# Experts' first rows in a fixed order of passes, and the up product as two column groups side by side

**Profiler page.** The page is one execution under the profiler, slowest core; times in us unless marked ns, Lnnn a source line. Parts: engine busy times, 40 slices in busy tenths (PEclk is TensorE's granted clock), DMA queues, the critical chain, the costliest instruction groups (busy, mean ns, idle before and its releaser), DMA issues.

```text
span 528.5 us, 9308 instructions
## 1 busy us (share of the span) xinstructions
PE 505.3 (96%) x3352; PEld 440.4 (83%) x3352; DVE 306.2 (58%) x580; ACT 241.7 (46%) x435; POOL 130.0 (25%) x168
## 2 busy tenths in 40 slices
PE   5899988799999999999999999999999999999995
PEld 4787768789999999999888888888888888888884
DVE  2887887567776777767645344363443545534431
ACT  1334543567576675666733343343433434334220
POOL 2987632032250532514470000030000003000002
PEclk9999999899999999999999999999999999999999
DMA  7999543753746647557364332233322226200002
GB/s 244 385 275 356 182 150 134 295 193 154 269 173 252 221 162 273 195 192 266 91 143 93 120 119 80 81 139 128 131 81 79 79 92 224 84 0 1 1 1 79
DMA packets 15917, 82.17 MB, mean 155 GB/s; under 512 B 3262, under 2 KB 3646, under 8 KB 7440
## 3 DMA queue, kind: packets, MB, share of 16 engines
q1 hardware_dynamic: 12240, 75.02, 40.8%
q0 software_dynamic: 2832, 6.64, 3.4%
q10 hardware_dynamic: 816, 0.12, 0.2%
HBM read 76.72 MB, written 6.30 MB: 157 GB/s over the span
## 4 chain that ended last, share of the span: by engine, by line
PE 86%; DVE 5%; issue 3%; DMA 3%; POOL 1%; ACT 1%; POOLq 0%; SPq 0%; ACTq 0%; DVEq 0%
PE up_ps L1147 13%; PE up_ps L1148 13%; PE up_ps L1149 13%; PE acc_ps L1154 10%; PE acc_ps L1148 8%; PE acc_ps L1147 8%; PE acc_ps L1149 8%; PE acc_ps L1155 5%; DMA rows<-token_rows,pick 2%; PE y_ps L992 1%; PE tp_ps L1139 1%; PE y_ps L1017 1%; DMA tile_in<-qkv 1%; PE sc_ps L978 1%; PE x_ps L1027 1%
## 5 line engine op out<-in xcount | busy, mean ns | idle before, releaser
L783 DVE TENSOR_TENSOR w_lo<-stage,w_hi 128x1024 fp32r<-128x1024 f32 x110 | 138.1, 1260 | 1.3 <-ACT w_hi L577 1.3
L577 ACT CAST w_hi<-stage 128x1024 fp32r<-128x1024 f32 x112 | 115.8, 1041 | 8.9 <-DMA stage<-experts 8.9
L954 DVE TENSOR_TENSOR act_out<-up_ps,act_out 128x512 f32<-128x512 f32 x48 | 33.2, 692 | 138.6 <-ACT act_out L661 138.6
L661 ACT ACTIVATE act_out<-up_ps 128x512 f32<-128x512 f32 x48 | 28.8, 600 | 154.8 <-PE up_ps L1149 154.8
L1154 PE MATMUL acc_ps<-h_two,w_hi 128*128 128x432 f32 x256 | 83.4, 378 | 0.0
L1147 PE MATMUL up_ps<-mid_hi,w_lo 128*128 128x512 f32 x192 | 75.8, 395 | 0.3 <-DVE h_two L959 0.3
L1149 PE MATMUL up_ps<-mid_hi,w_hi 128*128 128x512 f32 x192 | 75.7, 394 | 0.0
L1148 PE MATMUL up_ps<-mid_lo,w_hi 128*128 128x512 f32 x192 | 75.7, 394 | 0.0
L1148 PE MATMUL acc_ps<-w_lo,h_two 128*128 128x512 f32 x192 | 75.2, 392 | 0.0
L1147 PE MATMUL acc_ps<-w_hi,h_two 128*128 128x512 f32 x192 | 74.9, 390 | 0.0
L1149 PE MATMUL acc_ps<-w_hi,h_two 128*128 128x512 f32 x192 | 74.7, 389 | 0.0
(11 more groups left out here) (151 smaller groups left out, 738.9 us busy)
## 6 DMA issues: line engine op xcount, KB each, us to landing
stage<-experts SPq DMA_DIRECT2D x32, 1024.0 KB, 4.9
stage<-dense SPq DMA_DIRECT2D x24, 1024.0 KB, 4.8
tile_in<-qkv SPq DMA_DIRECT2D x7, 1024.0 KB, 8.4
stage<-qkv SPq DMA_DIRECT2D x3, 1024.0 KB, 9.5
token_rows<-x_wt SPq DMA_DIRECT2D x12, 256.0 KB, 6.1
tile_in<-qkv SPq DMA_DIRECT2D x4, 512.0 KB, 5.1
rows<-token_rows,pick POOLq DMA_INDIRECT x18, 5.5
out_sb<-decay SPq DMA_DIRECT2D x1, 256.0 KB, 5.1
```

The lines of the kernel that those rows point to most:

```text
L577: nc.scalar.copy(w_hi[:, ring, :, :], src).then_inc(hi_done, 1)
L661: nc.scalar.activation(act_out[:, g % 2, :], up_ps[:, g % 2, :], ACT.Sigmoid).then_inc(sig_done, 1)
L783: nc.vector.tensor_tensor(w_lo[:, ring, :, :], src, w_hi[:, ring, :, :].bitcast(F32), ALU.subtract).then_inc(lo_done, 1)
L954: nc.vector.tensor_tensor(act_out[:, g % 2, :], up_ps[:, g % 2, :], act_out[:, g % 2, :], ALU.mult).then_inc(silu_done, 1)
```

**Old kernel.**

- median of 3 runs: 531.14 us (530.6 to 532.25)
- the profiled execution's own time: 530.55 us
- its span in the profile: 528.5 us
- TensorE (PE) busy: 505.3 us, 96%
- VectorE (DVE) busy: 306.2 us, 58%
- ScalarE (ACT) busy: 241.7 us, 46%
- GpSimd (POOL) busy: 130.0 us, 25%
- DVE, split of weights, L783: 138.1 us in 110
- POOL, cross sums of the passes, L516: 25.7 us in 16

**Task.**

```python
# attention with decay: 2 x 8 heads, 768 positions, head_dim 64
state = gamma[None, :, None, None] * state + np.einsum('bhd,bhe->bhde', k[:, :, t], v[:, :, t])
y[:, :, t] = scale * np.einsum('bhd,bhde->bhe', q[:, :, t], state)
x = y.transpose(0, 2, 1, 3).reshape(1536, 512)
# experts: 8, each token goes to its best one, at most 384 tokens per expert
expert_idx = np.argmax(x @ w_gate, axis=1)
h = np.maximum(np.einsum('ecd,edf->ecf', disp, w1), 0.0)      # w1: 8 x 512 x 1024
y = np.einsum('ecf,efd->ecd', h, w2)                          # w2: 8 x 1024 x 512
out[i] = gate_w[i] * y[expert_idx[i], pos[i]]
# dense: 1536 tokens, 512 -> 2048 -> 512
h = x @ w_in
return (h * sigmoid(h)) @ w_out
```

**Modification.** Passes 0 to 7 take the first 256 rows of experts 0 to 7 in that order; only further rows (up to 5 more passes) are placed by the table. The loads of expert 1 and the gather for pass 1 stand ahead of the wait for the table. In the up product, the high weights meet high and low x in one matmul of 2 x 216 columns, and the low weights meet high x in one of 216. ScalarE copies the second half of the bank to SBUF, VectorE adds it to the first, and the ReLU and its low part read that sum. The sum of a pass's remainder and its cross terms (mid_lo) moves from GpSimd to VectorE, into the next pass. Splits of weights are issued in halves. In the first pass the table is computed in step 3 and the sorting in step 4 (before: 1 and 2), and x is split ahead of the ids.

The core of the diff, without the arithmetic of the table:

```diff
@@ -390,14 +398,17 @@
             sp.wait_ge(y_done, TILES)
             load_unit(3, experts[0, 3, :, :])
             store_rows(TILES - 1)
+            for u in range(UNITS):
+                sp.wait_ge(lo_done, 2 * u + 2)
+                load_unit(u, experts[1, u, :, :])
             sp.wait_ge(table_done, 1)
-            n_pass = sp.value_load(passes[0:1, 0:1], min_val=EXPERTS, max_val=PASSES - 1)
-            n_more = sp.value_load(passes[0:1, 1:2], min_val=EXPERTS - 1, max_val=PASSES - 2)
-            with sp.Fori(0, n_more) as p0:
-                p = p0 + 1
+            n_rest = sp.value_load(passes[0:1, 3:4], min_val=EXPERTS - 2, max_val=MOST - 2)
+            n_more = sp.value_load(passes[0:1, 1:2], min_val=EXPERTS - 1, max_val=MOST - 1)
+            with sp.Fori(0, n_rest) as p0:
+                p = p0 + 2
                 e = sp.value_load(table[0:1, bass.ds(p, 1), 0], min_val=0, max_val=EXPERTS - 1)
                 for u in range(UNITS):
-                    sp.wait_ge(lo_done, STEPS1 * p0 + 2 * u + 2)
+                    sp.wait_ge(lo_done, STEPS1 * (p0 + 1) + 2 * u + 2)
                     expert_units(u, e)
             with sp.Fori(0, BLOCKS) as b:
                 for u in range(STEPS2 // 2):
@@ -497,24 +508,22 @@
                 mark_places(t)
             for i in range(4):
                 pool.wait_ge(rows_out[i], 16 * len(range(i, TILES, 4)))
-            pool.wait_ge(class_done, 1)
-            n_pass = pool.value_load(passes[0:1, 0:1], min_val=EXPERTS, max_val=PASSES - 1)
             pool.sem_inc(mid_done, 2 + 2 * LATER)
-            with pool.Fori(0, n_pass) as p:
-                pool.wait_ge(table_done, 1)
+            pool.wait_ge(id_table_done, 1)
+            pool.wait_ge(half_done, 2)
+            nc.gpsimd.tensor_copy(pick[:], id_table[:, TILES:TILES + WIDE // PART]).then_inc(pick_copied, 1)
+            pool.wait_ge(pick_copied, 1)
+            gather_rows(token_rows, pick, last_row)
+            pool.wait_ge(table_done, 1)
+            n_more = pool.value_load(passes[0:1, 1:2], min_val=EXPERTS - 1, max_val=MOST - 1)
+            with pool.Fori(0, n_more) as p0:
+                p = p0 + 1
                 at = pool.value_load(table[0:1, bass.ds(p + 1, 1), 1], min_val=0, max_val=PLACES)
-                pool.wait_ge(id_table_done, 1)
                 pool.wait_ge(half_done, 2 * p + 2)
                 nc.gpsimd.tensor_copy(pick[:], id_table[:, bass.ds(at, WIDE // PART)]).then_inc(pick_copied, 1)
                 pool.wait_ge(pick_copied, p + 1)
                 pool.sem_inc(gather_turn, 1)
                 gather_rows(token_rows, pick, last_row)
-                col = pool.value_load(table[0:1, bass.ds(p, 1), 2], min_val=0, max_val=TOKENS)
-                for i in range(2):
-                    ds = slice(2 * i, 2 * i + 2)
-                    pool.wait_ge(acc_read, 4 * p + 2 * i + 6)
-                    nc.gpsimd.tensor_tensor(mid_lo[:, ds, bass.ds(col, WIDE)], rest[:, ds, :], acc_cross[:, ds, :],
-                                            ALU.add).then_inc(mid_done, 1)
 
             pool.wait_ge(compact_done, 1)
             for t in range(TILES):
...
@@ -617,25 +626,36 @@
             with act.Fori(0, n_pass) as p:
                 for f in range(STEPS1):
 
+                    def cross():
+                        act.wait_ge(up_done, STEPS1 * p + f + 1)
+                        nc.scalar.copy(act_out[:, f % 2, 0:WIDE], up_ps[:, f % 2, WIDE:2 * WIDE]).then_inc(cross_done, 1)
+
                     def hidden():
-                        act.wait_ge(up_done, STEPS1 * p + f + 1)
-                        nc.scalar.activation(h_two[:, f % HBUF, 0, 0:WIDE], up_ps[:, f % 2, 0:WIDE], ACT.Relu
+                        act.wait_ge(sum_done, STEPS1 * p + f + 1)
+                        nc.scalar.activation(h_two[:, f % HBUF, 0, 0:WIDE], act_out[:, f % 2, WIDE:2 * WIDE], ACT.Relu
                                              ).then_inc(h_hi_done, 1)
 
-                    def next_piece(g):
-
-
-                        split_hi(g, 16 * (p + 1) if g < RING else 16 * (p + 2))
-
+                    def next_piece(g, halves=(0, 1)):
+
+                        src, ring, u = piece(g)
+                        act.wait_ge(stage_in[u], 16 * (p + 1) if g < RING else 16 * (p + 2))
+                        for half in halves:
+                            last = nc.scalar.copy(w_hi[:, ring, half, :], src[:, half, :])
+                        if half == 1:
+                            last.then_inc(hi_done, 1)
+
+                    cross()
+                    if f < STEPS1 - 1:
+                        next_piece(f + AHEAD, (0,))
                     hidden()
                     if f < STEPS1 - 1:
-                        next_piece(f + AHEAD)
+                        next_piece(f + AHEAD, (1,))
                     if f == STEPS1 - 2:
                         next_piece(f + AHEAD + 1)
                     if f == STEPS1 - 1:
                         copy_xT(p + 1, 0)
                         copy_xT(p + 1, 1)
-                    if f == 3:
+                    if f == STEPS1 - 2:
                         act.wait_ge(table_done, 1)
                         col = act.value_load(table[0:1, bass.ds(p, 1), 2], min_val=0, max_val=TOKENS)
 
...
@@ -784,9 +806,12 @@
                                         ).then_inc(lo_done, 1)
 
             def split_half(slot, half):
+                split_part(slot, slot + 1, half)
+
+            def split_part(slot, n, half):
 
                 src, ring, u = piece(slot)
-                dve.wait_ge(hi_done, slot + 1)
+                dve.wait_ge(hi_done, n)
                 last = nc.vector.tensor_tensor(w_lo[:, ring, half, :], src[:, half, :],
                                                w_hi[:, ring, half, :].bitcast(F32), ALU.subtract)
                 if half == 1:
...
@@ -902,28 +937,46 @@
                                         x_two[:, 2 * i:2 * i + 2, 0, :].bitcast(F32), ALU.subtract
                                         ).then_inc(xT_lo_done, 1)
 
-            fill_ids()
             split_xT(0, 0)
             split_xT(0, 1)
+            fill_ids()
             split_half(1, 1)
             split_lo(2, 3)
 
+            def add_cross(p, col):
+
+                for i in range(2):
+                    ds = slice(2 * i, 2 * i + 2)
+                    dve.wait_ge(acc_read, 4 * p + 2 * i + 6)
+                    dve.wait_ge(mid_hi_done, 4 * p + 2 * i + 2)
+                    nc.vector.tensor_tensor(mid_lo[:, ds, bass.ds(col, WIDE)], rest[:, ds, :], acc_cross[:, ds, :],
+                                            ALU.add).then_inc(mid_done, 1)
+
             def expert_pass(p, between):
                 for f in range(STEPS1):
+                    dve.wait_ge(cross_done, STEPS1 * p + f + 1)
+                    nc.vector.tensor_tensor(act_out[:, f % 2, WIDE:2 * WIDE], up_ps[:, f % 2, 0:WIDE],
+                                            act_out[:, f % 2, 0:WIDE], ALU.add).then_inc(sum_done, 1)
+                    if f < STEPS1 - 1:
+                        split_part(f + LO_AHEAD, STEPS1 * p + f + LO_AHEAD + 1, 0)
                     dve.wait_ge(h_hi_done, STEPS1 * p + f + 1)
-                    nc.vector.scalar_tensor_tensor(h_two[:, f % HBUF, 1, 0:WIDE], up_ps[:, f % 2, 0:WIDE], 0.0,
+                    nc.vector.scalar_tensor_tensor(h_two[:, f % HBUF, 1, 0:WIDE], act_out[:, f % 2, WIDE:2 * WIDE], 0.0,
                                                    h_two[:, f % HBUF, 0, 0:WIDE].bitcast(F32), ALU.max, ALU.subtract
                                                    ).then_inc(h_lo_done, 1)
                     if f < STEPS1 - 1:
-                        split_lo(f + LO_AHEAD, STEPS1 * p + f + LO_AHEAD + 1)
+                        split_part(f + LO_AHEAD, STEPS1 * p + f + LO_AHEAD + 1, 1)
                     if f == STEPS1 - 2:
                         split_lo(f + LO_AHEAD + 1, STEPS1 * p + f + LO_AHEAD + 2)
                     if f < len(between):
                         between[f]()
+                    if f == LO_AHEAD and not between:
+                        add_cross(p - 1, last_col)
                     if f == STEPS1 - 1:
                         split_xT(p + 1, 0)
                         split_xT(p + 1, 1)
-                    if f == 3 and not between:
+                    if f == 1 and not between:
+                        last_col = dve.value_load(table[0:1, bass.ds(p - 1, 1), 2], min_val=0, max_val=TOKENS)
+                    if f == STEPS1 - 3 and not between:
                         col = dve.value_load(table[0:1, bass.ds(p, 1), 2], min_val=0, max_val=TOKENS)
                 for c in range(DC):
                     dve.wait_ge(mid_done, 2 * (p + LATER) + c // 2 + 1)
@@ -932,11 +985,12 @@
                     nc.vector.tensor_tensor(rest[:, c, :], acc_ps[:, c, 0:WIDE], done.bitcast(F32), ALU.subtract
                                             ).then_inc(acc_read, 1)
 
```

(98 more changed lines are left out.)

**Effect.** Run time stayed within half a per cent, down by 0.32%.

| | before | after |
|---|---|---|
| median of 17 runs | 530.33 us (528.72 to 532.25) | 528.62 us (525.5 to 531.3) |
| the profiled execution's own time | 530.55 us | 529.42 us |
| its span | 528.5 us | 527.6 us |

The ratio of the times is 0.9968, 95% interval 0.9954 to 0.9982: 1.7 us faster by the medians, where 11 us were forecast.

A forecast was written before the change was run, and what follows sets the result against it. The prediction took TensorE to bound the kernel around the change, almost never idle in the expert passes apart from the first. It summed 531.1 - 6.8 - 6.5 - 0.7 + 3 = 520.1 us and forecast 520 us, range 515.5 to 526.

The forecast's parts named there:

- the dense stage should not change: Dense stage, after the expert passes: the prediction expected no change there and counted no term for it.
- The up product: Expert passes: four matmuls fewer with the same columns save 0.107 us per step, 6.8 us over 64 steps.
- New waits of 0.4 us a pass: Expert passes, VectorE busy nearly 20 of 20.5 us, last hidden block alternating ScalarE and VectorE: 3 us lost in all.
- The first pass: First expert pass: gather and second expert's loads no longer wait for the table; 6.5 us won of some 8.6.
- The earlier start from splitting x ahead of the ids: Before the first pass: copying x ahead of the ids starts that pass perhaps 0.7 us earlier.
- The way to a slower kernel: Expert passes: VectorE becomes the limit, a pass grows to 23 us, time about 535 us; chance of slower 0.03.

**Why the prediction was wrong.**

The forecast was 520 us, with 515.5 to 526 us as the range; the change gave 528.62 us against 530.33 us before.

The main cause of the small gain is a transfer that the change moved. The prediction said that the dense stage should not change, and of GpSimd it counted only that its cross sums go away. But those sums had held GpSimd until the last pass's accumulators were read. Freed of them, it went on to scatter the sorted ids to HBM at 224.6 us, during the last expert pass, in place of 259.8 us. The three loads of dense weights issued beside it, at 230, 234 and 239 us, took 14.6, 14.5 and 16.3 us to land in place of 4.8. ScalarE waited 4.4 us for the weights, and behind that wait stood the ReLUs of the last pass's hidden blocks. TensorE stood idle 5.2 us up to 265 us, against 0.35 us before, and the granted clock was 0.86 and then 0.79 of full speed, worth some 3.4 us by an estimate (12 x 0.14 + 8 x 0.21). From a common point in the last pass to the end, 8.0 us were lost. With the scatter put back behind the last pass, and nothing else changed, the loads, issued at the same times, landed in 4.8 us and the kernel took 519.82 us: 8.8 us less than the change as it was made, and inside the range of the forecast. That this is so near to 520 us is in part luck: as the steps below show, the first pass gave less than was counted, and waits that were counted didn't come.

On small transfers the Trainium skill says, in DMA: Bandwidth & Descriptors, section Specifications, that below 512 bytes a DMA doesn't reach line rate and is done as a read-modify-write. On the rate the trace agrees: eight of the scatter's instructions, 4 KB, took 1.2% of sixteen engines' 15.8 us, some 1.3 GB/s for an engine, against 22 GB/s for the loads without them (both are estimates from the shares). No run here shows how the writes are done. The loss was not in the writes' own 1.2%, but in the packets of the loads, which took 89.3% of the engines' time for 2.09 MB, against 68.0% for 3.80 MB without the scatter.

The steps, one by one:

- The up product, forecast at 6.8 us from the distances of matmuls: right in kind and nearly in size. A steady pass went from 21.43 to 20.66 us, 0.77 us, which is 6.2 us over eight passes. Four matmuls fewer per step with the same columns are worth 0.1 us.
- New waits of 0.4 us a pass, 3 us in all, as VectorE comes near its limit: wrong, by 3 us in the safe direction. VectorE was indeed busy 20.70 of 22 us, but TensorE had no wait from 106 to 218 us. By the program, the splits run three steps ahead and the two up banks let a sum be late; no run tests which of these mattered.
- The first pass, forecast at 6.5 us won out of 8.6 us lost because neither the gather nor the loads would wait for the table: wrong. They no longer do, and TensorE's wait for the gather is gone. But from the first up product to the transposes of the second pass it took 41.2 us, where steady passes would have taken 34.3; before it was 44.3 against 35.8. The excess fell only from 8.5 to 6.9 us, so 1.7 us were won. VectorE took the gather's place as the limit: the table (3.3 us), the sorting (2.0 us) and the eight new sums are all in that pass, its chain runs from 76.5 to 99.3 us, and TensorE waited for it 3.7 us in all. The lower clock, which the prediction put down to the wait for the gather, came back behind a wait of 1.8 us for VectorE: 0.81 of full speed over 96 to 105 us in both kernels, some 1.7 us (an estimate, 9 x 0.19). Two runs show that VectorE is the limit. With the late scatter and the sorting moved to the dense stage the kernel took 518.24 us, 1.6 us less than with the late scatter alone. With the late scatter and the old up product in place of the new one the first pass was 3.3 us shorter, so that the whole kernel (522.32 us) lost only 2.5 us and not 6.2. In both, TensorE's clock stayed at 1.00 over 96 to 105 us.
- The earlier start from splitting x ahead of the ids, forecast at 0.7 us: the first up product began at 74.8 in place of 76.1 us, 1.2 us. But its second half then waited 0.67 us for the second half of x, and the next up product began at 77.44 us, against 77.51 before. The 1.2 us were thus used up at once and are part of the 6.9 us of excess.

Up to the transposes in the last pass the new kernel gained 8.95 us: 1.2 at the start, 1.7 in the first pass and 6.0 from the product. Less the 8.0 us behind them, that is 0.9 us, as the spans of the two profiles say (528.5 and 527.6 us). The prediction's sum missed by the 8.0 us at the step to the dense stage, which it didn't contain, by 4.3 us in the first pass and its start (2.9 us in place of 7.2) and by 0.7 us in the product; the waits that didn't come gave back 3.

The way to a slower kernel that the prediction named, VectorE as the limit of every pass, didn't come about. The danger was on the queue that it hadn't looked at, and the trace of the kernel before had a sign of it: of the dense loads issued beside its scatter, one took 15.5 us to land (issued at 267.8 us), where TensorE had no need of it yet.

**What to carry to other kernels.**

Before work is taken off an engine, read on in its program: whatever stood behind that work will now run earlier, and if it is a transfer, look at what else is on the DMA engines at that time. An engine busy 94% in a steady loop with some steps of lead cost nothing here, but one-off work placed beside that loop's work was paid for: 2.0 us of it, moved to a stage where the engine has slack, gave back 1.6 us. A wait that is removed gives back the lower clock behind it only if no other long wait takes its place. A gain counted from one removed wait is bounded by the next engine in line, so add up that engine's work in the same stretch first.

**What the runs showed of the hardware.**

1,536 writes of four bytes, 6 KB in all, made loads of 1 MB take 14.6 us in place of 4.8 us while they were under way, though their own packets filled about 1% of the DMA engines' time. What it is in the writes that does this was not tried. In the dense stage loads beside the same scatter were slow too: the slowest took 15.5 us in the kernel before and 8.0 us with the scatter put back. There a load has time to spare: TensorE was busy for all of 265 to 300 us in both kernels.

The granted clock fell to the lower level behind TensorE's waits of 3.27 and 0.66 us (before) and of 1.80 us (after), in the first pass. With the late scatter and either the old product or the sorting moved it stayed at the higher level in that pass. Where it fell it cost some 1.7 us (an estimate: 0.81 of full speed over 9 us).
